# Short row tiles of the expert stage: values and rests side by side in two down passes

### What does this kernel compute?

```python
def _moe_ref(x, w_gate, w_noise, noise, w1, w2):   # x 1536 x 512, 8 experts, w1 512 x 1024, w2 1024 x 512
    ...                                            # two experts and two weights top2_w for each token
    for e in range(E):
        for k in range(2):
            mask = top2[:, k] == e
            h = np.maximum(x[mask] @ w1[e], 0.0)
            out[mask] += top2_w[mask, k, None] * (h @ w2[e])
    return out

def _moe2_ref(x, w_in, w_out, s, b):               # w_in 512 x 2048, w_out 2048 x 512
    r = np.maximum(x @ w_in, 0.0)
    return (s * (r * r) + b) @ w_out
```

### What was edited?

A short last tile of at most 64 rows has its rests written into the same value tile, 64 columns behind its values, so that one weight load of 128 columns holds values in 0 to 63 and rests in 64 to 127. Two passes, with w2's value and w2's rest, then give both halves in the two halves of PSUM's partitions; the product of rest and rest, left out before, is included. VectorE copies the lower half to SBUF and adds it to the upper one, in place of ScalarE's copy, after the end-of-head table work for heads 1 to 4 and after the second part of head 0, ahead of gates_in. `Signals` gets as many load semaphores as there are tiles, which changes no work.

```diff
--- before.py
+++ after.py
@@ -51,6 +51,7 @@
 OVER = 8
 PART = 2 * P
 PART2 = P + HALF
+PAIRED = [p for p in range(E) if 0 < HEADS[p] % P <= HALF]
 EARLY_TILES = 7
 EARLY_BLOCKS = (("up", 0), ("up", 1), ("down", 0), ("up", 2), ("down", 1), ("up", 3), ("down", 2), ("down", 3))
 YUSED = 2 * N + SHORT
@@ -102,6 +103,10 @@
     return sum(len(row_tiles(rows)) for rows in HEADS[:p])
 
 
+def paired_before(p):
+    return sum(i < p for i in PAIRED)
+
+
 def units_before(p):
     return KF * p + (KF if p else 0)
 
@@ -148,6 +153,7 @@
         ha_hi = nc.alloc_sbuf_tensor_at("ha_hi", [P, 2, FT, PART], F32R, offset=top.at)
         ha_lo = nc.alloc_sbuf_tensor_at("ha_lo", [P, 2, FT, PART], F32R, offset=top.at + 2 * FT * PART * 4)
         yraw = top.tensor("yraw", [P, 2, 2 * DM], F32)
+        y_lower = yraw[0:HALF, 0, 0:DM]
         ord_i = top.tensor("ord_i", [P, NT, O_N], I32)
         ord_f = ord_i[:, :, :].rearrange("p t w -> p (t w)").bitcast(F32)
         ident = top.tensor("ident", [P, P], F32)
@@ -238,7 +244,8 @@
         moe = Place(top.at + XB_BYTES + HOLE_BYTES)
         x_hi = moe.tensor("x_hi", [P, KD, HEAD], F32R)
         x_lo = moe.tensor("x_lo", [P, KD, HEAD], F32R)
-        h_hi = moe.tensor("h_hi", [P, 2, FT, HEAD], F32R)
+        h_hi = moe.tensor("h_hi", [P, 2, FT, HEAD + HALF], F32R)
+        assert moe.at <= top.at + XB_BYTES + HOLE_BYTES + 3 * FG * CHUNK * 4
         moe = Place(top.at + XB_BYTES + HOLE_BYTES + 3 * FG * CHUNK * 4)
         ysb = moe.tensor("ysb", [P, 4, DM], F32)
         h_lo = moe.tensor("h_lo", [P, 2, FT, HEAD], F32R)
@@ -302,15 +309,16 @@
         class Signals:
 
 
-            def __init__(self, tag):
-                self.xb_in = [sem(f"{tag}_xb_in{t}") for t in range(4)]
+            def __init__(self, tag, tiles):
+                self.xb_in = [sem(f"{tag}_xb_in{t}") for t in range(tiles)]
                 self.xb_turned, self.xhi_ready, self.xlo_ready = (sem(f"{tag}_xb_turned"), sem(f"{tag}_xhi_ready"),
                                                                   sem(f"{tag}_xlo_ready"))
                 self.up_done, self.hhi_ready, self.hlo_ready = (sem(f"{tag}_up_done"), sem(f"{tag}_hhi_ready"),
                                                                 sem(f"{tag}_hlo_ready"))
                 self.y_done, self.y_read, self.y_stored = sem(f"{tag}_y_done"), sem(f"{tag}_y_read"), sem(f"{tag}_y_stored")
 
-        head, over = Signals("head"), Signals("over")
+        head, over = Signals("head", 4), Signals("over", len(row_tiles(SHORT)))
+        y_moved = sem("y_moved")
         over_raw_in, over_whi, over_wlo, over_done = (sem("over_raw_in"), sem("over_whi"), sem("over_wlo"), sem("over_done"))
 
         yg_in, yraw_in = [sem(f"yg_in{i}") for i in range(2)], [sem(f"yraw_in{i}") for i in range(2)]
@@ -787,8 +795,7 @@
                 for i in range(KF):
                     up_split(head, KF + i, PART2, i)
                 turned_head(1)
-                for t, m in enumerate(row_tiles(PART2)):
-                    y_copy(head, 2 + t, 2 + t, m)
+                y_copy(head, 2, 2, P)
 
             def do_head(p):
                 for i in range(KF):
@@ -801,7 +808,8 @@
                 if p >= 1:
                     act.wait_ge(head.y_stored, 16 * tiles_before(p))
                 for t, m in enumerate(row_tiles(HEADS[p])):
-                    y_copy(head, tiles_before(p) + t, t, m)
+                    if m > HALF:
+                        y_copy(head, tiles_before(p) + t, t, m)
 
             def overflow_step(b):
                 tiles = row_tiles(SHORT)
@@ -1048,6 +1056,11 @@
             def up_split(sg, n, rows, i, hi=h_hi, lo=h_lo):
                 dve.wait_ge(sg.hhi_ready, n + 1)
                 at = i // FT % 2
+                last = rows % P
+                if sg is head and 0 < last <= HALF:
+                    rows -= last
+                    dve.scalar_tensor_tensor(out=hi[:, at, i % FT, rows + HALF:rows + HALF + last], in0=ps[:, i % FT, rows:rows + last], scalar=0.0,
+                                             in1=hi[:, at, i % FT, rows:rows + last].bitcast(F32), op0=ALU.max, op1=ALU.subtract)
                 dve.scalar_tensor_tensor(out=lo[:, at, i % FT, 0:rows], in0=ps[:, i % FT, 0:rows], scalar=0.0,
                                          in1=hi[:, at, i % FT, 0:rows].bitcast(F32), op0=ALU.max, op1=ALU.subtract
                                          ).then_inc(sg.hlo_ready, 1)
@@ -1392,6 +1405,15 @@
                 for t, m in enumerate(row_tiles(HEADS[p])):
                     x_split(head, turns_before(p) + t, x_lo, x_hi, t, m)
 
+            def y_sum(p, m):
+
+                n = tiles_before(p + 1)
+                dve.wait_ge(head.y_done, n)
+                dve.tensor_copy(y_lower[0:m, :], ps[HALF:HALF + m, 5, :]).then_inc(y_moved, 1)
+                dve.wait_ge(y_moved, paired_before(p) + 1)
+                dve.wait_ge(head.y_read, n)
+                dve.tensor_tensor(ysb[0:m, 3, :], ps[0:m, 5, :], y_lower[0:m, :], ALU.add).then_inc(head.y_read, 1)
+
             def do_head(p):
                 if p == 1:
                     gates_in()
@@ -1405,6 +1427,8 @@
                     order_tokens()
                 if p == 3:
                     overflow_tables()
+                if p in PAIRED:
+                    y_sum(p, HEADS[p] % P)
 
             def overflow_step(b):
                 for k in range(PIECES):
@@ -1421,6 +1445,7 @@
                 for i in range(KF):
                     up_split(head, KF + i, PART2, i)
                 turned_head(1)
+                y_sum(0, PART2 % P)
 
             second_part()
             for p in range(1, E - 1):
@@ -1714,6 +1739,12 @@
                         between(t)
                     for f in range(FT):
                         cols = bass.ds(slot + (W2AT + (g * FT + f) * DM), DM)
+                        if sg is head and m <= HALF:
+                            both = hid_hi[:, g % 2, f, t * P:(t + 1) * P]
+                            pe.matmul(ps[:, bank + t, :], both, w_hi[:, cols], start=(g == 0 and f == 0), stop=False, skip_group_check=True)
+                            mm = pe.matmul(ps[:, bank + t, :], both, w_lo[:, cols], start=False,
+                                           stop=(g == HGROUPS - 1 and f == FT - 1), skip_group_check=True)
+                            continue
                         toks = slice(t * P, t * P + m)
                         mm = three_passes(pe, ps[0:m, bank + t, :], hid_hi[:, g % 2, f, toks], hid_lo[:, g % 2, f, toks], w_hi[:, cols],
                                           w_lo[:, cols], g == 0 and f == 0, g == HGROUPS - 1 and f == FT - 1)
```

### What did one profiled run look like?

One profiled execution on the slowest core, in us unless ns is written; L12 is line 12 of the kernel. 1 busy time (PEld: TensorE's weight loads), 2 busy tenths in 40 slices (PEclk: granted clock), 3 DMA queues, 4 the chain that ended last, 5 costly groups with the idle time before them and its releaser, 6 DMA issues.

```text
span 688.1 us, 10450 instructions
## 1 busy us (share of the span) xinstructions
PE 672.8 (98%) x4048; PEld 557.1 (81%) x4050; DVE 263.5 (38%) x574; ACT 213.3 (31%) x498; POOL 307.6 (45%) x278
## 2 busy tenths in 40 slices
PE   7999989999999999999999999999999999999998
PEld 3575778888788888888998888888888888888886
DVE  6676776241321214221121155843515235052230
ACT  3775863221221212122121213321324113151231
POOL 1635525768998385888899545102040020200000
PEclk9999989999999999999999999999999999999999
DMA  8998323799989393985969597902020020100001
GB/s 241 283 274 277 125 104 159 268 397 362 364 301 348 127 393 138 332 290 176 402 238 397 196 409 262 383 3 61 1 99 24 1 62 0 62 0 1 1 0 62
DMA packets 53129, 131.15 MB, mean 191 GB/s; under 512 B 6950, under 2 KB 8230, under 8 KB 53078
## 3 DMA queue, kind: packets, MB, share of 16 engines
q0 software_dynamic: 28080, 82.62, 33.8%
q1 hardware_dynamic: 24998, 47.83, 21.3%
HBM read 104.23 MB, written 25.41 MB: 188 GB/s over the span
## 4 chain that ended last, share of the span: by engine, by line
PE 90%; DMA 4%; SPq 2%; issue 1%; POOL 1%; ACT 1%; DVE 0%; ACTq 0%
PE ps L382 27%; PE ps L383 27%; PE ps L384 27%; DMA wg<-in_w_gate_dram 2%; PE ps L1694 2%; PE ps L1628 1%; PE ps L1553 1%; PE ps L1645 1%; SPq L345 1%; DMA xb<-x_sorted 1%; PE ps L1603 1%; POOL x_sorted L585 1%; DMA x_sorted<-x_sb,pos_i 1%; PE ps L1911 1%; PE ps L1548 1%
## 5 line engine op out<-in xcount | busy, mean ns | idle before, releaser
L552 POOL TENSOR_TENSOR w_lo<-w_raw,w_hi 128x1024 fp32r<-128x1024 f32 x56 | 134.4, 2415 | 20.1 <-DMA w_hi<-in_w_pieces_dram 18.4
L1051 DVE SCALAR_TENSOR_TENSOR h_lo<-ps,h_hi 128x192 fp32r<-128x192 f32 (+7 forms) x64 | 35.1, 548 | 192.7 <-ACT h_hi L745 192.7
L382 PE MATMUL ps<-w_hi,h_hi 128*128 128x512 f32 (+2 forms) x216 | 86.8, 402 | 0.0
L382 PE MATMUL ps<-x_hi,w_hi 128*128 128x192 f32 (+7 forms) x256 | 85.8, 335 | 0.0
L384 PE MATMUL ps<-x_hi,w_lo 128*128 128x192 f32 (+7 forms) x256 | 85.7, 335 | 0.0
L383 PE MATMUL ps<-x_lo,w_hi 128*128 128x192 f32 (+7 forms) x256 | 85.6, 334 | 0.0
L745 ACT ACTIVATE h_hi<-ps 128x192 fp32r<-128x192 f32 (+7 forms) x64 | 31.0, 484 | 175.5 <-PE ps L384 175.5
L384 PE MATMUL ps<-w_hi,h_lo 128*128 128x512 f32 (+2 forms) x216 | 84.7, 392 | 0.0
L383 PE MATMUL ps<-w_lo,h_hi 128*128 128x512 f32 (+2 forms) x216 | 84.6, 392 | 0.0
L1475 DVE SCALAR_TENSOR_TENSOR sqr<-relu,sbb 128x512 f32<-128x512 f32 x48 | 36.2, 754 | 113.0 <-ACT relu L916 112.2
L383 PE MATMUL ps<-y_lo,w_hi 128*128 128x512 f32 (+1 forms) x200 | 76.1, 381 | 0.0
(11 more groups left out here) (235 smaller groups left out, 1115.9 us busy)
## 6 DMA issues: line engine op xcount, KB each, us to landing
w_raw<-in_w_pieces_dram POOLq DMA_DIRECT2D x56, 512.0 KB, 14.4
w_hi<-in_w_pieces_dram POOLq DMA_DIRECT2D x56, 512.0 KB, 15.2
x_sorted<-zrow SPq DMA_DIRECT2D x7, 896.0 KB, 14.4
xb<-x_sorted SPq DMA_DIRECT2D x22, 256.0 KB, 7.1
y_sorted<-ysb SPq DMA_DIRECT2D x22, 256.0 KB, 2.0
w_raw<-in_w_pieces_dram SPq DMA_DIRECT2D x8, 512.0 KB, 6.4
w_hi<-in_w_in_dram POOLq DMA_DIRECT2D x8, 512.0 KB, 7.2
w_raw<-in_w_in_dram SPq DMA_DIRECT2D x8, 512.0 KB, 8.4
```

The source lines that it names most:

```text
L382: pe.matmul(acc, l_hi, r_hi, start=start, stop=False, skip_group_check=True)
L552: pool.tensor_tensor(piece(w_lo, slot, k), piece(w_raw, slot, k), piece(w_hi, slot, k).bitcast(F32), ALU.subtract).then_inc(pieces_split, 1)
L1051: dve.scalar_tensor_tensor(out=lo[:, at, i % FT, 0:rows], in0=ps[:, i % FT, 0:rows], scalar=0.0, in1=hi[:, at, i % FT, 0:rows].bitcast(F32 ...
```

### How fast was the old version?

| | before |
|---|---|
| median of 3 executions | 690.14 us (689.41 to 696.7) |
| the profiled execution, its span | 688.1 us |
| TensorE matmuls busy | 672.8 us, 98%, 4048 instructions |
| TensorE weight loads busy | 557.1 us, 81% |
| VectorE busy | 263.5 us, 38%, 574 instructions |
| ScalarE busy | 213.3 us, 31% |
| GpSimd busy | 307.6 us, 45% |
| chain that ended last | PE 90%, DMA 4%, SP queue 2% |
| mean granted TensorE clock | 0.990 |

### What was expected?

The prediction took TensorE to bound the kernel where the change acts, busy for 98% of the span. From 690.1 us it took off 10.0 for removed matmuls and added 1.2 for VectorE: 681.3 us, range 679.6 to 684.2.

### What happened to the run time?

The edit saved 1.0% of the run time.

The changed kernel takes 682.3 us (median of 6 executions, 679.97 to 684.82) against 689.77 us for the kernel before (median of 6, one of them at 696.7): ratio 0.9899, 95% interval 0.9871 to 0.9928, so 5.0 to 8.9 us less. The profiled execution took 679.97 us, with a span of 678.3 us and a granted clock of 0.992.

The account below looks back on a forecast made before the run.

Parts of the forecast that it names:

- What bounds the kernel and what a removed matmul is worth: Last row tile of five heads: TensorE bounds; four matmuls for six save 0.51 us per group, 10 us over twenty groups.
- Elsewhere nothing: Apart from the boundaries behind heads 0 and 3, VectorE's added copies, sums and strips were to cost TensorE no time.
- VectorE behind head 0: Boundary to head 1: copy and sum push the 2.9 us gate chain, so the split comes late for TensorE; 0.3 us lost.
- VectorE behind head 3: Boundary to head 4: the split behind the tables ends near 280.9 us, TensorE wants it at 279.9; 0.9 us lost.

### Why was the prediction right, and where it was not?

The prediction was 681.3 us, range 679.6 to 684.2, faster by over 1% at 0.88; 682.3 us came out, 1.1% below the kernel before. Direction, size and bound held; of the 8.8 us forecast 7.5 came, and one step of the sum was wrong.

**What bounds the kernel and what a removed matmul is worth: right.** The experts are worked off as eight heads of rows, numbered from 0, and the change acts on the last tile of heads 0 to 4, in four groups of products each. Four matmuls at 0.227 us in place of six in 1.42 us were to save 0.51 us per group, 2.0 us per head. Between the first up products of neighbouring heads the traces show 2.03, 1.98 and 2.02 us for heads 1 to 3, and 1.95 us for head 4 (40.69 to 38.74 us) in a run where VectorE's table work ahead of it was moved away. The main cause of the measured gain is just this: TensorE runs without a pause there, and 32 matmuls less in heads 1 to 4 carry 7.4 of the 7.6 us between the traces.

**"Elsewhere nothing": the step that failed.** The sum let head 0 give its full 2 us, less 0.3 us for VectorE. It gave 0.24 us, since head 1 can't start before GpSimd has split the first four weight pieces of expert 1 into rounded values and rests, and these come by DMA engines with a share of 1.00 to 1.05. TensorE waited 1.58 us for them. The sign was in the rows before: a GpSimd split began at 145.60 and took 2.49 us, ending at 148.09, and head 1 began at 148.24. That no wait was listed meant a tie, not slack. TensorE's own rows show it too: head 1's first product came 0.38 us behind the one before it, not 0.23. With head 0 alone put back to three passes the kernel took 681.8 us, ratio 0.9899, as with the whole change; with 0.8 MB of clearing traffic left out ahead of the weights the same two-pass products reached head 1 in 21.78 us instead of 23.48, while the kernel before did not move (23.59 for 23.72). How much of head 0's 1.8 to 1.9 us is left varies with when its products begin and when the weights are split: 0.2 us in the trace after, 1.0 us in the trace where head 0 alone had the two passes, began 0.44 us later against the weight transfers and had its weights 0.34 us sooner.

**VectorE behind head 0, put at 0.3 us: no loss in this trace.** The forecast took VectorE's chain of small gate operations behind head 0 at the 2.9 us that it had taken before. 1.7 us of that was one operation of 128x24 with 1.88 us that stood beside a GpSimd split and ended with it; after the change it took 0.19 us, the chain 1.2 us, and TensorE, itself late, never waited. It was luck of timing: with the change and a clearing transfer for head 2 moved behind head 0's stores, two operations of the chain stood beside GpSimd splits and took 2.27 and 2.57 us, and TensorE waited 1.15 us. What the chain would cost where TensorE is not late for the weights was not measured, since it was moved in that run.

**VectorE behind head 3, put at 0.9 us: right in mechanism, a little smaller.** TensorE waited 0.33 us for the split and restarted slowly, its next product 0.29 us later in place of 0.18; with VectorE's table work moved from the end of head 3 to its middle head 4 took 38.74 in place of 39.33 us, so 0.6 us.

Together: 10.0 forecast as gross gain, 9.9 found (five heads at 1.94 to 2.03); 1.2 forecast as loss, 2.3 found (1.7 weights, 0.6 VectorE). That leaves 7.6 us, and the medians differ by 7.5. The forecast lies so near in part by luck: the 1.7 us that it had put at nothing were partly made up by 0.6 us less at VectorE.

Of the 9.9 some 0.3 to 0.4 us are not the matmuls' worth, but what the kernel before had itself lost at the hand-over to head 1: with less or later clearing traffic it took 23.58 and 23.59 us for the second part of head 0 and 43.50 us for head 1, instead of 23.72 and 43.77. Against these the change gives 1.81 us in each of the two heads (21.78 and 41.69 us, the latter with head 0 in three passes). Their last tile has 64 rows, and its six matmuls took 1.38 us in most groups; the forecast had priced every head by the 1.42 us of a 48-row tile.

The single sizes come from single traces; the timed intervals, 1.9 us to each side, confirm the sum and not its parts. Unexplained is the total with the two passes in head 0 alone, 1.7 us below before by the medians against 0.6 us in its trace; the interval, 0 to 2.8 us, holds both.

### What carries over to other kernels?

When work is taken out of the bounding engine, look at every hand-over of that stage for the producer's end time, not only for listed waits: one that ends within a fraction of a microsecond of its use is the next bound, and swallows the gain from there on. Price added work on an engine from rows that had nothing beside them, and look at what the rows' neighbours were doing before moving it: the same tables took 8.3 us at one place and 17.1 us at another, and the wait that this made cost TensorE its full clock for the products behind it. Where executions scatter by more than the term in question, compare stretches between fixed points of the traces.

### What did the runs show of the hardware?

VectorE's small operations with two operands in SBUF stood still while GpSimd's split of 128x1024 ran. In the run with the clearing cut and the tables moved, such an operation on 128x8 began at 246.41 us, took 2.09 us and ended at 248.5, near the end of the first of four GpSimd splits (246.09 + 9.92 / 4 = 248.57); the next three took 4.77 us together and ended at 253.52 (246.09 + 3 x 2.48 = 253.53). The same operations take 0.17 to 0.2 us when GpSimd is idle. Reductions, which read one operand, were not held: at 253.81 and 254.07 us, beside the fourth split, two took 0.22 and 0.16 us, as without it, and the two-operand sum of 128x8 behind them took 1.89 us. Two operands are not the whole of the condition: a pair of one-operand operations on 128x8 at 243.03 us (0.36 us in the trace after) took 1.34 us, past the end of another split at 244.13. VectorE's splits with an operand in PSUM kept their 0.55 us beside a GpSimd split. The Trainium skill, SBUF — State Buffer, section "Who interferes with whom", describes an exclusive lock of a port pair that the two engines share: whichever comes second is blocked until the first has ended. These traces agree for VectorE coming second.

Full DMA engines showed as a share of 1.00 to 1.05 at 360 to 373 GB/s over the stretch, up to 413 GB/s within 4 us. Weight pieces of 1 MB (value and raw) were then split 3.3, 4.1 and 4.0 us apart (beginning at 131.90, 135.19, 139.27 and 143.30 us in the trace after), so that they came at less than the engines' rate, since the SyncE queue took its part: 2.05 MB in the first 18 us against 4.19 MB for the weights.

After 7 us without a product TensorE's granted clock was 0.50 (1.2 GHz) for 4 us and back at 1.00 within 2 us more; products of 512 columns followed each other after 0.43 us at the lower clock and after 0.23 us at the full one. The wait of 1.58 us ahead of head 1 left the clock of its stretches at 1.00.
